# Attention scores of the first batch on six PSUM banks at once, last keys behind the sums, and w_in split by GpSimd alone

## The chip, the cores and the metric

One core of one Trainium2 chip runs the kernel. The time is the device time of one launch in microseconds (us). A profiled execution also has a span, from its first to its last instruction.

## What is computed

Attention with capped scores, followed by a feed-forward layer. The shapes are 4 batches, 12 heads, 448 rows, head size 64; then 1792 tokens of width 768 and a hidden width of 2048. All is float32.

```python
def _attn_ref(q, k, v, cap):
    scale = 1.0 / np.sqrt(q.shape[-1])
    scores = scale * np.matmul(q, k.transpose(0, 1, 3, 2))
    scores = cap * np.tanh(scores / cap)
    scores = scores - np.max(scores, axis=-1, keepdims=True)
    attn = np.exp(scores)
    attn = attn / (np.sum(attn, axis=-1, keepdims=True) + 1e-09)
    return np.matmul(attn, v)

def _moe_ref(x, w_in, w_out, s, b):
    h = x @ w_in
    r = np.maximum(h, 0.0)
    g = s * (r * r) + b
    return g @ w_out
```

`x` is the attention's output with the 12 heads side by side (448 rows a batch, 768 columns).

## The kernel before

**Pairs of heads.** Heads are taken two at a time: p = 0 to 23, six pairs for each batch. The 448 keys of a head are three full tiles of 128 and a rest of 64; the rests of both heads share one tile through `k_ab`. So a pair has seven score tiles of 128x448 (TILES): four in the first group (key tiles 0 and 1 of both heads), three in the last (key tile 2 of both, and the shared rest, number AB). TensorE writes them into the four banks of `scores`; the last group uses banks 0 to 2 again, and so has to wait until ScalarE has taken the first (`last_scores`, L268). ScalarE makes the tanh of a group from PSUM into `e` (`first_tanh`, `last_tanh`) and then the exponential in place (`exponential`). `e` has two slots, p % 2.

**Product and sums.** `values(p)` (L278) multiplies by v into bank 0 of `first_banks(p)`, which for the first six pairs is in turn `pv` and `hid`. VectorE adds the seven tiles of `e` into `e_sum` (L479, L486, and L490 twice for the shared rest, 64 partitions each). In batch 0 TensorE then sums over the partitions with a matrix of ones (`sums`, L295, into bank 1 of the same pair of banks), and VectorE turns the result (L496), adds the guard (L498), inverts (L501), spreads it (L503), multiplies the product by it (L539, `x_done`) and splits x into `x_hi` (L544) and `x_lo` (L546) for products in the fp32r format. From pair 6 on VectorE does the sums itself (`invert`).

**Order on each engine.** Each engine goes through its own program in order; waits stand in front of single instructions. Of batch 0, TensorE's order per step is `first_scores(p+1)`, `values(p)`, `last_scores(p+1)`, `sums(p)`. VectorE's is two casts of w_in (L468), `invert_first(p)`, `scale_pair(p)`, `add_first_e(p+1)`, `add_last_e(p+1)`. From pair 6 on the hidden layer of the batch before (`hidden_chunk`, three matmuls each, L320 to L322) fills TensorE between scores and values; its first chunk waits for the product of pair 5 to be scaled (`x_done`, L312), since that product stood in `hid`. The last stage is the second layer (L334 to L336).

**w_in.** It comes in 24 pieces of 128x512 through the four slots of `work`, SyncE starting two loads per step in batch 0 behind the loads of q and k (`load_qk` waits until the scores of an earlier pair are done), the rest in batch 1. VectorE casts a piece into `w_hi` (L468); GpSimd subtracts that from the piece into `w_lo` (L637); then the slot is free.

Of the kernel before, what the change touches and what calls it, by code (L numbers as in the profile page):

```python
# [12 lines left out]
P = 128  # L13
DM = H * D
FULL = S // P
# [5 lines left out]
PAIRS = H // 2  # L21
ALL = B * PAIRS

G1 = 2 * (FULL - 1)
G2 = 3
TILES = G1 + G2
AB = TILES - 1
VT = 2 * FULL + 2

PIECE = 512  # L30
# [14 lines left out]
def attention_ffn(nc, q_k, v, cap, w_in, w_out, s, b, y_t):  # L45
    hidden = nc.dram_tensor("hidden_scratch", (B - 1, JT, P, S), F32).ap()
    ctx = ExitStack()
    with ctx:
# [91 lines left out]
            if n > 0:  # L140
                eng.wait_ge(semaphore, n)

        def first_banks(p):

            return hid if p % 2 else pv

        def pv_out(p):
            return first_banks(p)[:, 0, 0:S] if p < PAIRS else pv[:, p % 2, 0:S]

        def tiles_in(first, last):  # L150

# [19 lines left out]
        def _(sp):  # L171
            def load_qk(p):
                i = p % QK_SLOTS
                batch, c = divmod(p, PAIRS)
                reach(sp, scores_done, 2 * (p - QK_SLOTS + 1))
                sp.dma_start(qk[:, i].rearrange("p a n -> p (a n)"), q_k[batch, c]).then_inc(qk_in[i], 16)
                sp.dma_start(k_ab[0:D, i, 0:D], q_k[batch, c, 0:D, S + FULL * P:]).then_inc(qk_in[i], 16)
                sp.dma_start(k_ab[D:P, i, D:P], q_k[batch, c, D:P, S + FULL * P:]).then_inc(qk_in[i], 16)
# [74 lines left out]
        def _(pe):  # L253
            def first_scores(p):
                i = p % QK_SLOTS
                pe.wait_ge(qk_in[i], 48 * (p // QK_SLOTS + 1))

                reach(pe, tanh_done, 2 * p)
                for t in range(FULL - 1):
                    for head in range(2):  # L260
                        rows = slice(head * D, (head + 1) * D)
                        last = nc.tensor.matmul(scores[:, 2 * t + head, 0:S], qk[rows, i, 1, t * P:(t + 1) * P],  # L262
                                                qk[rows, i, 0, :], start=True, stop=True)
                last.then_inc(scores_done, 1)

            def last_scores(p):
                i = p % QK_SLOTS
                pe.wait_ge(tanh_done, 2 * p + 1)  # L268
                if p == 0:
                    pe.wait_ge(zeros_ready, 4)  # L270
                nc.tensor.matmul(scores[:, 2, 0:S], k_ab[:, i, :], qk[:, i, 0, :], start=True, stop=True)  # L271
                for head in range(2):
                    rows = slice(head * D, (head + 1) * D)
                    last = nc.tensor.matmul(scores[:, head, 0:S], qk[rows, i, 1, (FULL - 1) * P:FULL * P],  # L274
                                            qk[rows, i, 0, :], start=True, stop=True)
                last.then_inc(scores_done, 1)

            def values(p):  # L278
                i, of = p % QK_SLOTS, p % 2
                out = pv_out(p)  # L280
                pe.wait_ge(v_in[i], 48 * (p // QK_SLOTS + 1))
                pe.wait_ge(exp_done, 2 * (p + 1))

                reach(pe, x_done, p - 1)
                for t in range(FULL + 1):
                    for head in range(2):
                        rows = slice(head * D, (head + 1) * D)

                        tile = (head * FULL + t) * D if t < FULL else (2 * FULL + head) * D
                        of_e = 2 * t + head if t < FULL else AB  # L290
                        last = nc.tensor.matmul(out[rows], v_sb[:, i, tile:tile + D], e[:, of, of_e, :],  # L291
                                                start=t == 0, stop=t == FULL)
                last.then_inc(pv_done, 1)

            def sums(p):  # L295
                out = first_banks(p)
                pe.wait_ge(e_sum_done, 4 * (p + 1))
                reach(pe, sums_read, p - 1)
                for head in range(2):
                    rows = slice(head * D, (head + 1) * D)  # L300
                    last = nc.tensor.matmul(out[rows, 1, 0:S], ones[:], e_sum[:, head, :], start=True, stop=True)
                last.then_inc(sums_done, 1)

            def hidden_chunk(batch, chunk):
# [4 lines left out]
                    reach(pe, relu_done, n - 1)  # L309
                if n == 0 and c == 0:  # L310

                    pe.wait_ge(x_done, PAIRS)  # L312
                if batch == 0 and c == 0 and j % JPP == 0:
                    pe.wait_ge(w_in_hi, CT * (j // JPP + 1))
                    pe.wait_ge(w_in_lo, CT * (j // JPP + 1))
# [26 lines left out]
            pe.wait_ge(ones_ready, 1)  # L342
            for _ in range(WARM_UP):
                nc.tensor.matmul(pv[0:D, 0, 0:D], ones[:], ones[:], start=True, stop=True)  # L344
            first_scores(0)
            last_scores(0)
            for p in range(PAIRS):
                first_scores(p + 1)
                values(p)
                last_scores(p + 1)  # L350
                sums(p)

            for p in range(PAIRS, ALL):
                batch, c = divmod(p, PAIRS)
# [23 lines left out]
        def _(act):  # L378
            def first_tanh(p):
                of = p % 2  # L380
                act.wait_ge(scores_done, 2 * p + 1)

                reach(act, pv_done, p - 1)
                reach(act, e_sum_done, 4 * (p - 1))
                nc.scalar.activation(e[:, of, 0:G1, :], scores[:, 0:G1, 0:S], ACT.Tanh, scale=tanh_scale  # L385
                                     ).then_inc(tanh_done, 1)

            def last_tanh(p):
                act.wait_ge(scores_done, 2 * p + 2)
                nc.scalar.activation(e[:, p % 2, G1:TILES, :], scores[:, 0:G2, 0:S], ACT.Tanh, scale=tanh_scale  # L390
                                     ).then_inc(tanh_done, 1)

            def exponential(p, group):
                tiles = slice(0, G1) if group == 0 else slice(G1, TILES)
                act.wait_ge(tanh_done, 2 * p + group + 1)
                nc.scalar.activation(e[:, p % 2, tiles, :], e[:, p % 2, tiles, :], ACT.Exp, scale=cap_c  # L396
                                     ).then_inc(exp_done, 1)

# [22 lines left out]
            nc.scalar.activation(const[:, 6:7], abs_cap, ACT.Exp, scale=-1.0).then_inc(guard_done, 1)  # L421
            act.wait_ge(guard_done, 1)
            nc.scalar.mul(guard_c, const[:, 6:7], GUARD).then_inc(guard_done, 1)
            for p in range(PAIRS + 1):
                first_tanh(p)
                exponential(p, 0)
                last_tanh(p)
                exponential(p, 1)

            for p in range(PAIRS, ALL):  # L430
                batch, c = divmod(p, PAIRS)
# [30 lines left out]

        @block.vector
        def _(dve):
            def w_in_high(piece):
                f, c = divmod(piece, CT)
                dve.wait_ge(w_in_in[piece % 4], 16 * (piece // 4 + 1))
                nc.vector.tensor_copy(w_hi[:, f * JPP:(f + 1) * JPP, c * P:(c + 1) * P],  # L468
                                      work[:, piece % 4, :].rearrange("p (j n) -> p j n", n=P)
                                      ).then_inc(w_in_hi, 1)  # L470

            def add_first_e(p):
                dve.wait_ge(exp_done, 2 * p + 1)

                if p <= PAIRS:
                    reach(dve, sums_done, p)
# [4 lines left out]

            def add_last_e(p):
                of = p % 2
                dve.wait_ge(exp_done, 2 * p + 2)
                dve.wait_ge(e_sum_done, 4 * p + 1)
                nc.vector.tensor_tensor(e_sum[:], e_sum[:], e[:, of, 4:6, :], ALU.add).then_inc(e_sum_done, 1)  # L486
                dve.wait_ge(e_sum_done, 4 * p + 2)
                for head in range(2):
                    rows = slice(head * D, (head + 1) * D)
# [3 lines left out]
            def invert_first(p):  # L493

                dve.wait_ge(sums_done, p + 1)
                nc.vector.transpose(turned[:, 0, :], first_banks(p)[:, 1, 0:S]).then_inc(sums_read, 1)  # L496
                dve.wait_ge(sums_read, p + 1)
                nc.vector.tensor_scalar(recips[:, 0, :], turned[:, 0, :].rearrange("p (n i) -> p n i", i=BLOCK)[:, :, 0],  # L498
                                        guard_c, None, ALU.add).then_inc(inverse_done, 1)
# [75 lines left out]
            dve.wait_ge(const_step, 4)  # L575
            dve.sem_inc(const_ready, 1)
            dve.wait_ge(guard_done, 2)
            w_in_high(0)
            w_in_high(1)
            add_first_e(0)  # L580
            add_last_e(0)
            for p in range(PAIRS):
                if p + 1 < PAIRS:
                    w_in_high(2 * p + 2)
                    w_in_high(2 * p + 3)
                invert_first(p)
                scale_pair(p)
                add_first_e(p + 1)
                add_last_e(p + 1)
            invert(PAIRS)  # L590

            for p in range(PAIRS, ALL):
                batch, c = divmod(p, PAIRS)
                if batch == 1 and c < 4:
                    for piece in range(12 + 3 * c, 15 + 3 * c):
                        w_in_high(piece)
                if p + 1 < ALL:
                    add_first_e(p + 1)
                for j in tiles_in(SHARE * c, SHARE * c + 8):
# [26 lines left out]
        def _(pool):  # L626
# [6 lines left out]
            for piece in range(PIECES):  # L633
                f, c = divmod(piece, CT)
                of = slice(f * JPP, (f + 1) * JPP), slice(c * P, (c + 1) * P)
                pool.wait_ge(w_in_hi, piece + 1)
                nc.gpsimd.tensor_tensor(w_lo[:, of[0], of[1]], work[:, piece % 4, :].rearrange("p (j n) -> p j n", n=P),  # L637
                                        w_hi[:, of[0], of[1]].bitcast(F32), ALU.subtract).then_inc(w_in_lo, 1)


# [26 lines left out]
```

## Time and profile before

| | us |
|---|---|
| median of 3 runs | 658.17 |
| the runs | 658.17, 658.07, 3653.71 |
| the profiled execution's own time | 658.21 |
| its span | 656.4 |
| TensorE (PE) busy | 644.7 (98% of the span) |
| VectorE (DVE) busy | 339.0 (52%) |
| ScalarE (ACT) busy | 247.2 (38%) |
| GpSimd (POOL) busy | 36.7 (6%) |

The granted TensorE clock is 0.999 of full speed over the span. In the profile a line such as L479 is a line of the kernel; "PE" is matmul, "PEld" TensorE's weight load, "SPq" the queue of SyncE that issues transfers. Behind a row, in brackets, stands how long the engine was idle before it and what ended that. Several instructions of one group that follow each other are merged into one row with their count.

### The profile page before, as it was taken

Reading aid. Unit: us, or ns where it says so; the run is one execution under the profiler, and the core shown is the slowest. Engines: PE = TensorE matmul, PEld = TensorE weight load, DVE = VectorE, ACT = ScalarE, POOL = GpSimd, SP = SyncE. Lnnn points to the kernel's source line nnn. Section 1 sums busy time; section 2 is a strip of 40 time slices with the busy share of each in tenths; the row PEclk is TensorE's granted clock in tenths of the full one; section 3 lists DMA queues with packets and bytes.
Section 4 is the critical chain, followed back from the end, with each engine's and each line's share of the span. In section 5 each row is a group of like instructions: output and inputs, shape, how many; then the busy total and the mean of one; then the engine's idle time right before and its main releaser. Section 6 shows DMA issues by size and latency. Waiting matters only on the chain.

```text
span 656.4 us, 7953 instructions
## 1 busy us (share of the span) xinstructions
PE 644.7 (98%) x3098; PEld 494.9 (75%) x3098; DVE 339.0 (52%) x611; ACT 247.2 (38%) x255; POOL 36.7 (6%) x32
## 2 busy tenths in 40 slices
PE   7999999999999999999999999999999999999998
PEld 4333666666666666666667999999999999999997
DVE  2798977798666666676676423322332121113111
ACT  5777444444444444444440323222322121213110
POOL 2331321210000000000000000000000000000000
PEclk9999999999999999999999999999999999999999
DMA  7543143324222222222111411123152233215002
GB/s 217 169 145 108 37 123 119 106 76 132 86 87 73 86 87 72 87 87 72 57 43 42 159 48 49 49 72 109 43 191 62 57 128 90 64 28 183 1 0 85
DMA packets 38101, 57.94 MB, mean 88 GB/s; under 512 B 11440, under 2 KB 29872, under 8 KB 38064
## 3 DMA queue, kind: packets, MB, share of 16 engines
q1 hardware_dynamic: 37632, 57.43, 28.0%
q8 instruction: 25, 0.41, 0.3%
q14 instruction: 12, 0.10, 0.1%
q10 hardware_dynamic: 432, 0.00, 0.0%
HBM read 40.90 MB, written 16.52 MB: 87 GB/s over the span
## 4 chain that ended last, share of the span: by engine, by line
PE 94%; DVE 4%; ACT 1%; issue 1%; DVEq 0%
PE hid L320 13%; PE hid L322 12%; PE hid L321 12%; PE pv L291 9%; PE scores L334 8%; PE scores L335 8%; PE scores L336 8%; PE scores L262 5%; PE pv L334 4%; PE pv L335 4%; PE pv L336 4%; PE scores L274 3%; PE scores L271 2%; PE pv L344 1%; DVE e_sum L490 1%; DVE e_sum L486 1%
## 5 line engine op out<-in xcount | busy, mean ns | idle before, releaser
L320 PE MATMUL hid<-x_hi,w_hi 128*128 128x448 f32 x384 | 143.9, 375 | 0.3 <-DVE xt L539 0.3
L322 PE MATMUL hid<-x_hi,w_lo 128*128 128x448 f32 x384 | 140.3, 365 | 0.0
L321 PE MATMUL hid<-x_lo,w_hi 128*128 128x448 f32 x384 | 140.2, 365 | 0.0
L320 PEld LDWEIGHTS hid<-x_hi,w_hi 128*128 128x128 f32 x384 | 72.1, 188 | 29.3 <-issue 23.1
L334 PE MATMUL scores<-x_hi,w_hi 128*128 128x448 f32 x256 | 93.5, 365 | 0.0
L335 PE MATMUL scores<-x_lo,w_hi 128*128 128x448 f32 x256 | 93.5, 365 | 0.0
L336 PE MATMUL scores<-x_hi,w_lo 128*128 128x448 f32 x256 | 93.5, 365 | 0.0
L557 DVE SCALAR_TENSOR_TENSOR x_lo<-e,const,x_hi 128x448 fp32r<-128x448 f32 x48 | 32.1, 683 | 103.8 <-ACT x_hi L410 103.8
L396 ACT ACTIVATE e<-e,const 128x1792 f32<-128x1792 f32 (+1 forms) x48 | 77.0, 1604 | 1.6
L322 PEld LDWEIGHTS hid<-x_hi,w_lo 128*128 128x128 f32 x384 | 72.1, 188 | 5.7
L321 PEld LDWEIGHTS hid<-x_lo,w_hi 128*128 128x128 f32 x384 | 72.2, 188 | 5.2
L410 ACT ACTIVATE x_hi<-e,const 128x448 fp32r<-128x448 f32 x48 | 31.3, 669 | 104.5 <-PE pv L336 104.5
L291 PE MATMUL pv<-e,v_sb 128*64 128x448 f32 x336 | 67.8, 545 | 0.0
L406 ACT ACTIVATE hidden_sb<-hid 128x448 f32<-128x448 f32 x48 | 25.9, 540 | 87.7 <-PE hid L322 84.6
L385 ACT ACTIVATE e<-scores,const 128x1792 f32<-128x1792 f32 x24 | 42.2, 1758 | 44.1 <-PE scores L262 44.1
L291 PEld LDWEIGHTS pv<-e,v_sb 128*64 128x64 f32 x336 | 22.2, 136 | 42.6 <-issue 42.6
L335 PEld LDWEIGHTS scores<-x_lo,w_hi 128*128 128x128 f32 x256 | 48.1, 188 | 3.8
L334 PEld LDWEIGHTS scores<-x_hi,w_hi 128*128 128x128 f32 x256 | 48.1, 188 | 3.8
L336 PEld LDWEIGHTS scores<-x_hi,w_lo 128*128 128x128 f32 x256 | 48.1, 188 | 3.8
L486 DVE TENSOR_TENSOR e_sum<-e_sum,e 128x896 f32<-128x896 f32 x24 | 26.2, 1090 | 46.8 <-ACT e L396 46.2
L390 ACT ACTIVATE e<-scores,const 128x1344 f32<-128x1344 f32 x24 | 33.2, 1382 | 44.3 <-PE scores L274 44.3
L552 DVE SCALAR_TENSOR_TENSOR work<-work,const 128x448 f32<-128x448 f32 x16 | 11.0, 685 | 70.0 <-ACT work L406 70.0
(67 smaller groups left out, 721.3 us busy)
## 6 DMA issues: line engine op xcount, KB each, us to landing
qk<-q_k SPq DMA_DIRECT2D x24, 448.0 KB, 3.3
hidden_scratch<-hidden_sb SPq DMA_DIRECT2D x48, 224.0 KB, 2.0
e<-hidden_scratch SPq DMA_DIRECT2D x48, 224.0 KB, 2.8
work<-w_in SPq DMA_DIRECT2D x24, 256.0 KB, 4.1
e<-w_out SPq DMA_DIRECT2D x16, 384.0 KB, 3.1
y_t<-qk SPq DMA_DIRECT2D x24, 224.0 KB, 2.0
v_sb<-v SPq DMA_DIRECT2D x24, 192.0 KB, 2.4
k_ab<-q_k SPq DMA_DIRECT2D x48, 16.0 KB, 3.0
```

Of the source, the lines that this page charges most:

```text
L262: last = nc.tensor.matmul(scores[:, 2 * t + head, 0:S], qk[rows, i, 1, t * P:(t + 1) * P], qk[rows, i, 0, :], start=True, stop=True)
L291: last = nc.tensor.matmul(out[rows], v_sb[:, i, tile:tile + D], e[:, of, of_e, :], start=t == 0, stop=t == FULL)
L320: nc.tensor.matmul(out, w_hi[:, j, w], x_hi[:, batch % 2, c, :], start=c == 0, stop=False)
L321: nc.tensor.matmul(out, w_hi[:, j, w], x_lo[:, batch % 2, c, :], start=False, stop=False)
L322: last = nc.tensor.matmul(out, w_lo[:, j, w], x_hi[:, batch % 2, c, :], start=False, stop=c == CT - 1)
L334: nc.tensor.matmul(y_acc(c), w_hi[:, j, w], ring(x_hi, n), start=j == 0, stop=False)
L335: nc.tensor.matmul(y_acc(c), w_hi[:, j, w], ring(x_lo, n), start=False, stop=False)
L336: last = nc.tensor.matmul(y_acc(c), w_lo[:, j, w], ring(x_hi, n), start=False, stop=j == JT - 1)
L385: nc.scalar.activation(e[:, of, 0:G1, :], scores[:, 0:G1, 0:S], ACT.Tanh, scale=tanh_scale).then_inc(tanh_done, 1)
L390: nc.scalar.activation(e[:, p % 2, G1:TILES, :], scores[:, 0:G2, 0:S], ACT.Tanh, scale=tanh_scale).then_inc(tanh_done, 1)
L396: nc.scalar.activation(e[:, p % 2, tiles, :], e[:, p % 2, tiles, :], ACT.Exp, scale=cap_c).then_inc(exp_done, 1)
L486: nc.vector.tensor_tensor(e_sum[:], e_sum[:], e[:, of, 4:6, :], ALU.add).then_inc(e_sum_done, 1)
```

## The change

- `EARLY` is 7: for pairs 0 to 6 the scores have three groups in place of two, and `groups(p)` counts them. Tiles of key tiles 0 and 1 go to the four banks of `scores` (`early_first`), those of key tile 2 to the two banks of `hid` (`early_second`), the shared rest to bank 0 of `hid` once ScalarE has taken the second group (`early_ab`).
- `pv` and `hid` no longer take turns. Product and sums of pairs 0 to 5 all stand in `pv`, so `values(p)` waits for `x_done` of pair p-1, and `sums(p)` for `sums_read` of pair p-1.
- TensorE's order per step is `early_first(p+1)`, `early_second(p+1)`, `values(p)`, `sums(p)`, `early_ab(p+1)`.
- ScalarE makes six activations a pair in place of four: tanh of 4 tiles, tanh of 2, exp of 4, exp of 2, tanh of 1, exp of 1.
- VectorE's adds of the shared rest wait for the third exponential. Its 24 casts of w_in are gone; GpSimd makes them, each in front of its subtraction.
- The first hidden chunk waits for the last tanh of pair 6 in place of `x_done` of pair 5.

```diff
+EARLY = PAIRS + 1
-        def first_banks(p):
-            return hid if p % 2 else pv
+        def groups(p):
+            return 3 * min(p, EARLY) + 2 * max(p - EARLY, 0)
...
+            def early_first(p):
+                pe.wait_ge(qk_in[p % QK_SLOTS], 48 * (p // QK_SLOTS + 1))
+                if p > 0:
+                    pe.wait_ge(tanh_done, groups(p - 1) + 1)
+                early_tiles(p, range(FULL - 1), scores)
+            def early_second(p):
+                reach(pe, tanh_done, groups(p))
+                early_tiles(p, range(FULL - 1, FULL), hid)
+            def early_ab(p):
...
+                pe.wait_ge(tanh_done, groups(p) + 2)
+                nc.tensor.matmul(hid[:, 0, 0:S], k_ab[:, i, :], qk[:, i, 0, :], start=True, stop=True
+                                 ).then_inc(scores_done, 1)
...
-                pe.wait_ge(exp_done, 2 * (p + 1))
-                reach(pe, x_done, p - 1)
+                pe.wait_ge(exp_done, groups(p + 1))
+                reach(pe, x_done, p if p <= PAIRS else p - 1)
...
-                reach(pe, sums_read, p - 1)
+                reach(pe, sums_read, p)
...
-                    pe.wait_ge(x_done, PAIRS)
+                    pe.wait_ge(tanh_done, groups(EARLY))
...
-            first_scores(0)
-            last_scores(0)
+            early_first(0)
+            early_second(0)
+            early_ab(0)
             for p in range(PAIRS):
-                first_scores(p + 1)
+                early_first(p + 1)
+                early_second(p + 1)
                 values(p)
-                last_scores(p + 1)
                 sums(p)
+                early_ab(p + 1)
...
-            for p in range(PAIRS + 1):
+            for p in range(EARLY):
                 first_tanh(p)
+                early_second_tanh(p)
                 exponential(p, 0)
-                last_tanh(p)
                 exponential(p, 1)
+                early_ab_tanh(p)
+                exponential(p, 2)
...
                 nc.vector.tensor_tensor(e_sum[:], e_sum[:], e[:, of, 4:6, :], ALU.add).then_inc(e_sum_done, 1)
+                dve.wait_ge(exp_done, groups(p + 1))
...
-                if p + 1 < PAIRS:
-                    w_in_high(2 * p + 2)
-                    w_in_high(2 * p + 3)
                 invert_first(p)
...
             for piece in range(PIECES):
...
+                pool.wait_ge(w_in_in[piece % 4], 16 * (piece // 4 + 1))
+                nc.gpsimd.tensor_copy(w_hi[:, of[0], of[1]], source).then_inc(w_in_hi, 1)
                 pool.wait_ge(w_in_hi, piece + 1)
```

In TensorE's program the place between the scores of pair 1 and those of pair 2 reads so before (L262 is `first_scores`, L291 `values`, L271 and L274 `last_scores`, L301 `sums`):

```order
L262 MATMUL scores<-qk 128x448 [waits tanh_done,qk_in1]
L262 MATMUL scores<-qk 128x448 x3
L291 MATMUL pv<-e,v_sb 64x448 [waits exp_done,v_in0]
L291 MATMUL pv<-e,v_sb 64x448 x7
L271 MATMUL scores<-qk,k_ab 128x448 [waits tanh_done]
L274 MATMUL scores<-qk 128x448 x2
L301 MATMUL pv<-e_sum,ones 64x448 [waits e_sum_done]
L301 MATMUL pv<-e_sum,ones 64x448
```

And of the change (L275 is `early_tiles`, L324 `values`, L333 `sums`, L298 `early_ab`):

```order
L275 MATMUL scores<-qk 128x448 [waits tanh_done,qk_in1]
L275 MATMUL scores<-qk 128x448 x3
L275 MATMUL hid<-qk 128x448 [waits tanh_done]
L275 MATMUL hid<-qk 128x448
L324 MATMUL pv<-e,v_sb 64x448 [waits exp_done,v_in0]
L324 MATMUL pv<-e,v_sb 64x448 x7
L333 MATMUL pv<-e_sum,ones 64x448 [waits e_sum_done]
L333 MATMUL pv<-e_sum,ones 64x448
L298 MATMUL hid<-qk,k_ab 128x448 [waits tanh_done]
```

The sums have moved ahead of the shared rest's product, and key tile 2 has moved ahead of the values.

GpSimd's program, at the first two pieces of w_in, reads so in the change (before it was the TENSOR_TENSOR rows alone):

```order
L674 CAST w_hi<-work 128x4x128 [waits w_in_in0,zeros_ready]
L676 ISA
L676 TENSOR_TENSOR w_lo<-work,w_hi 128x4x128 [waits w_in_hi]
L674 CAST w_hi<-work 128x4x128 [waits w_in_in1]
L676 TENSOR_TENSOR w_lo<-work,w_hi 128x4x128 [waits w_in_hi]
```

A cast stands ahead of each subtraction and waits for the transfer, where before only VectorE waited for it.

## Rows read from the trace of the kernel before

**Rows 1.** Windows: us, then busy us of PE (x count) and other engines.
```profile
66.30:656.40 590.10, 586.95 (x2822) 471.68 (x2822) 292.23 (x530) 200.93 (x224) 19.05 (x12) 1.00 0.26 80
```

**Rows 2.** Chain of waits, pair 3 and the start of the hidden layer: start us, us, what.
```profile
46.33 0.99 PE hid L301 x4
47.35 0.66 DVE turned L496
48.04 0.24 DVE recips L498
49.26 0.64 DVE xt L539
49.92 0.40 DVE x_hi L544
50.89 1.10 DVE e_sum L479
52.08 1.10 DVE e_sum L486
53.21 0.62 DVE e_sum L490
...
66.34 0.47 PE hid L320
```

**Rows 3.** Timeline, VectorE: start us, us, engine, line, operation, idle before.
```profile
10.19 0.43 DVE L468 CAST w_hi<-work 128x512 fp32r<-128x512 f32 x1 [3.52 <-DMA work<-w_in]
...
21.57 0.65 DVE L496 STREAM_TRANSPOSE turned<-pv 128x448 f32<-128x448 f32 x1 [3.26 <-PE pv L301]
...
46.31 0.76 DVE L468 CAST w_hi<-work 128x512 fp32r<-128x512 f32 x2
...
63.75 0.65 DVE L496 STREAM_TRANSPOSE turned<-hid 128x448 f32<-128x448 f32 x1 [1.07 <-PE hid L301]
```

**Rows 4.** Timeline, TensorE, pair 0's values to sums, and the scores of pair 7.
```profile
15.49 3.23 PE L291 MATMUL pv<-e,v_sb 128*64 128x448 f32 x16
18.65 1.02 PE L271 MATMUL scores<-qk,k_ab 128*128 128x448 f32 x2
...
20.55 0.97 PE L301 MATMUL pv<-e_sum,ones 128*64 128x448 f32 x4
...
64.26 1.77 PE L262 MATMUL scores<-qk 64*128 64x448 f32 x8 [0.55 <-ACT e L390]
```

**Rows 5.** Timeline, ScalarE, pair 0.
```profile
8.43 1.75 ACT L385 ACTIVATE e<-scores,const 128x1792 f32<-128x1792 f32 x1 [1.24 <-PE scores L262]
10.22 1.79 ACT L396 ACTIVATE e<-e,const 128x1792 f32<-128x1792 f32 x1
12.26 1.38 ACT L390 ACTIVATE e<-scores,const 128x1344 f32<-128x1344 f32 x1 [0.25 <-PE scores L274]
```

**Rows 6.** Timeline, VectorE beside GpSimd at 29 and at 77 us.
```profile
29.23 2.62 POOL L637 TENSOR_TENSOR w_lo<-work,w_hi 128x512 fp32r<-128x512 f32 x2 [8.56 <-DVE w_hi L468]
30.66 1.22 DVE L498 TENSOR_SCALAR recips<-turned,const 128x14 f32<-128x14 f32 x1
...
76.59 4.94 POOL L637 TENSOR_TENSOR w_lo<-work,w_hi 128x512 fp32r<-128x512 f32 x3 [18.95 <-DVE w_hi L468]
78.21 2.17 DVE L479 TENSOR_TENSOR e_sum<-e 128x896 f32<-128x896 f32 x1
```

**Rows 7.** Timeline of SyncE's queue, and the landing of w_in pieces (tile work, 0 to 66 us).
```profile
20.66 0.33 SPq L176 DMA_DIRECT2D qk<-q_k  x1
22.18 1.06 SPq L192 DMA_DIRECT2D work<-w_in  x2
...
DMA to landing us min/median/max: 3.0/4.0/5.1
```

**Rows 8.** Timeline, GpSimd's small fills at the start.
```profile
0.27 0.11 POOL L660 MEMSET const-float32-1.0<- 128x1 f32 x1
...
0.74 0.25 POOL L628 MEMSET k_ab<- 64x192 f32 x1 [0.29 <-POOLq L660]
```

## What the change should do to the time

> **What bounds the kernel now.** I read the windows first. From 66.3 us to the end TensorE is busy 586.95 of 590.10 us [rows 1]: nothing the change touches is waited for there, and the total can only move by moving the start of that stage, the first hidden matmul at 66.34 us [rows 2]. A gain or loss in batch 0 passes one to one into the span.
>
> The chain of waits says what sets 66.34. From pair 1 on it stays on VectorE and leaves it only for the sums: sums on TensorE at 46.33, then turning, guard, inverse, product, x_hi, x_lo, and the adds of the next pair from 50.89, the last about 53.8 to 54.5 [rows 2]. I call S(p) the start of the turning of pair p. VectorE's own work is 3.54 us from S to the first add (47.35 to 50.89) and 3.6 us of adds; then TensorE's sums take 1.05. Together 8.2 us a pair; S(3) = 47.35 and S(5) = 63.75 are two such cycles apart [rows 2, 3]. The two casts of w_in (0.76 us) lie inside VectorE's wait for the sums, 46.31 to 47.07, with the sums back at 47.35 [rows 2, 3]. Taking them off VectorE therefore saves nothing in a steady cycle. The first turning is different: S(0) = 21.57 after 3.26 us of idling, because the sums stood behind the last scores, 18.65 to 20.55 [rows 3, 4].
>
> **The order of TensorE and ScalarE, with GpSimd left aside.** ScalarE: 448 more columns cost 0.37 us (1.75 against 1.38) [rows 5], so the tanh of two tiles is 1.01 and of one tile 0.64, and the exponentials 0.03 more each. Pair 0: tanh 8.43 to 10.2, second tanh to 11.2, exp to 13.05, second exp to 14.1, rest's tanh to 14.8, its exp to 15.5. TensorE's key tile 2 of pair 1 waits for that tanh at 14.8 and ends at 15.8; values of pair 0 take 3.16 (15.49 to 18.65 [rows 4]), to 18.95; sums follow at once, and S(0) = 19.95, 1.6 us earlier than 21.57.
>
> From there VectorE cycles at 8.2 as before if the others keep up. TensorE's work per pair is 1.77 + 0.95 + 3.16 + 0.95 + 0.95 = 7.8 us [rows 4], key tile 2 taken like the rest's product. Counted from S(p): rest's product until 0.95, first scores until 2.7, key tile 2 until 3.65, values (which now wait for the product of pair p, scaled at 2.55, and so don't wait) until 6.8, sums when VectorE has added at 7.15. So 0.35 us are to spare. ScalarE has seven microseconds of work in 8.2. Thus S(1) = 28.15 and S(5) = 60.95 against 63.75: 2.8 us gained, 1.6 at the start and the other 1.2 from the delay at 30.66 (below), its follow-up and the first cycle's waits.
>
> At the end a part is given back. Before, S(5) to the hidden layer took 66.34 - 63.75 = 2.6 us. Now TensorE has after the sums: rest's product (0.95), ScalarE's tanh of it (0.7 with the hand-overs), first scores of pair 7 (1.77 [rows 4]), 3.5 us in all. Chunk 5, which needs x_lo of pair 5 at S + 3.54, comes five chunks later and is covered. Hidden layer at 64.45: **1.9 us earlier**. That is the sum without GpSimd.
>
> **GpSimd's casts.** Here I expect the gain to be lost. Rows 6 show what VectorE and GpSimd do to each other. The guard's TENSOR_SCALAR takes 1.22 us at 30.66 where it takes 0.24 elsewhere [rows 2, 6], and ends just as GpSimd's second subtraction does (31.85). The add at 78.21 takes 2.17 beside a running subtraction, and 1.10 alone; GpSimd's three take 4.94 in place of three times 1.31, so it waits too. Turning, reciprocal and the product from PSUM show no such stretch. So one of the two stands still until the other's instruction ends, for these kinds: guard, cast, x_lo and all adds. A subtraction (1.31) that got in first costs VectorE up to 1.1, so the last 0.2 of it doesn't block. The page "SBUF — State Buffer" of the Trainium skill (section "Who interferes with whom") has this as an exclusive lock, for VectorE instructions in a two-port mode or with two SBUF inputs against GpSimd instructions that read SBUF. This case's trace agrees for the subtraction (1.22 against 0.24, 2.17 against 1.10); by that rule a one-input cast blocks as well, which no row here shows, and it speaks against this change.
>
> Before, GpSimd had two subtractions a pair, started by VectorE's own cast and so lying mostly in its wait for the sums. Now it has two casts and two subtractions, started by the transfer.
>
> A cast on GpSimd is in no row. Below: a fill costs 0.11 for one element and 0.25 for 192 [rows 8], 0.73 ns each, so 0.48 us for 512 written elements. Above: the two-input subtraction, 1.31. On VectorE a cast of 512 is 0.38 [rows 3] and a two-input x_lo about 0.57, 0.65 for 512; the ratio 0.58 gives 0.76, and I take **0.7**, blocking 0.5. The Trainium skill's "GPSIMD Engine Reference", section "Elementwise — side-by-side cycle accounting", gives 1.03 cycles an element at 1.2 GHz for light bodies, by which 512 elements are an estimated 0.44 us and 0.55 with the fill's 0.11; the sum below would then be about 1 us less.
>
> Step by step, with pieces 0 and 1 in by 10.2 to 10.8 [rows 3]:
> - *Pair 0.* GpSimd is busy 10.2 to 14.2. The first add, ready at 13.05, runs 14.0 to 15.1. Then they alternate: cast 15.1, add 15.6 to 16.7, subtraction 16.7, first half add 17.8 to 18.4, cast 18.4, second half add 18.9 to 19.5. Sums: S(0) = 20.6, 0.65 late.
> - *Pair 1.* Pieces 4 and 5 are there. x_hi waits 0.2 for a cast, x_lo 1.1 for a subtraction; adds start at 25.45. The next pieces are issued after the loads of q and k, 1.5 us behind the released scores (20.66 to 22.18), and land 4.0 later [rows 7]: S + 0.9 + 1.5 + 4.0, here 27.0. One cast (0.5) and one subtraction (1.1) get in before the half adds. S(1) = 20.6 + 8.2 + 2.9 = 31.7.
> - *Pairs 2 to 4.* Landing at S + 6.4 falls into the half adds (5.86 to 7.15): the cast gets in ahead of the second, 0.5. The subtraction and the second piece fall into the wait for the sums and beside turning, reciprocal and product. 8.7 a pair: S(4) = 57.8.
> - *Pair 5.* No new piece: S(5) = 66.0, hidden layer at 69.5.
>
> That is 3.2 us later than 66.34. Later pieces are split in batch 1 beside hidden matmuls; the cover there is TensorE's unbroken work [rows 1], and w_in is needed six pieces at a time, the next ones tens of microseconds on, so nothing is added. Span 656.4 + 3.2 = 659.6; the profiled run's own time was 658.21, 1.8 above its span and equal to the median of 658.17 within 0.05. Forecast **661.4 us**, 0.5% slower, which the bound of 2% (about what a measurement of this kernel can tell from no change) calls the same.
>
> **Rivals.**
> - *Faster by up to 2 us (656.3 to 658.1).* The place is the arrival of the pieces against the half adds. If they land after S + 7.15 (landing 4.8 or more; the row has up to 5.1 [rows 7]), or a cast doesn't block, the cost falls away: casts block in seven places, 3.5 us, leaving 657.9; with no collision at all 656.3. For it: the reordering gains 1.9 on every path. Against: four pieces are in hand at once in pair 0.
> - *Casts near the subtraction's price (666 to 671).* At 1.27 the seven places cost 0.57 more each, 4 us, and GpSimd works 5.2 of 8.2 us, so guard and x_hi are caught in three pairs, 1 us each: 668.5. Also if pieces land in 3.0 to 3.5 us, the subtraction precedes the second half add, 1.1 in each of three pairs: 664.7.
> - *TensorE becomes the bound.* Spare are 0.35 us a pair; if single-buffered `pv` or the rest's tanh costs more, say 0.6, then 0.25 x 5 = 1.3 us: 657.6 without collisions, hidden under them otherwise.
>
> **How the numbers follow.** Forecast with its variants (659 to 665): 0.5. Faster side or level (656 to 658.9): 0.28. Slow casts (665 to 671.3): 0.18. Beyond 671.3: 0.04. The range 655.9 to 667.5 leaves out the upper part of the slow casts. Faster by over 2% would need 13 us out of a stage of 66 whose VectorE work stays: 0.01. Slower by over 2% (671.3): 0.04. Same: 0.95.
>
> **What the changed profile would show.** First turning at 20.6 (about 19.95 means pair 0 had no collision). GpSimd's cast near 0.7 where VectorE is idle. Adds and x_lo of 1.6 to 2.2 us in pairs 0 and 1, one half add of 1.1 in later pairs. Turnings 8.7 apart in pairs 2 to 4 and 8.2 for the last. First hidden matmul at 69.5, and 590 us from there to the end. If half adds are never stretched, the forecast is wrong towards faster; if the hidden stage itself grows, the whole argument is.

## The result: 0.9% slower, and where the time went

| | before | changed |
|---|---|---|
| median, us | 658.12 | 664.0 |
| the runs, us | 658.07, 658.08, 658.17, 3653.71 | 661.73, 661.99, 666.0, 666.96 |
| ratio to before (95% interval) | | 1.0088 (1.0059 to 1.0118) |
| profiled execution: its time and span, us | 658.21, 656.4 | 661.73, 659.7 |

One launch of the kernel before took 3653.71 us, for which nothing here has an explanation; without it the median would be 658.08. The four runs of the changed kernel fall into two pairs. The mean granted TensorE clock is 0.997 in the two near 662 and 0.992 in the two near 666.5. The profiled execution is the 661.73 one; what the other pair has more is a question of its own, taken up in the experiments.

First the windows view of the changed kernel, in the columns of [rows 1] (us, busy of PE, PEld, DVE, ACT, POOL, then granted clock, DMA share, GB/s): batch 0, then the 110 us behind it. (Here and below, PEld stands between PE and DVE.)

```profile
0.00:69.50 69.50, 56.48 (x276) 23.29 (x276) 47.82 (x69) 47.48 (x45) 35.48 (x42) 0.98 0.54 163
69.50:180.00 110.50, 110.50 (x518) 74.22 (x517) 85.92 (x159) 53.23 (x45) 17.67 (x15) 1.00 0.30 93
```

From the first hidden matmul to the end are 659.7 - 69.62 = 590.1 us, before 656.4 - 66.34 = 590.1. TensorE is busy for 586.96 us of them, before for 586.95 [rows 1]. All of the 3.3 us arise in batch 0, while GpSimd is busy there for 35.5 us, where it was 17.7 before.

VectorE's timeline of the changed kernel (columns as in [rows 3]); L540 is the turning, L542 the guard, L590 x_lo, L522 and L529 the adds, L534 the two half adds:

```profile
12.73 2.13 DVE L522 TENSOR_TENSOR e_sum<-e 128x896 f32<-128x896 f32 x1 [6.00 <-ACT e L444]
16.16 2.47 DVE L534 TENSOR_TENSOR e_sum<-e_sum,e 64x448 f32<-64x448 f32 x2
20.14 0.65 DVE L540 STREAM_TRANSPOSE turned<-pv 128x448 f32<-128x448 f32 x1 [1.51 <-PE pv L333]
23.20 1.58 DVE L590 TENSOR_TENSOR x_lo<-xt,x_hi 128x448 fp32r<-128x448 f32 x1
27.08 1.57 DVE L534 TENSOR_TENSOR e_sum<-e_sum,e 64x448 f32<-64x448 f32 x2
29.73 0.65 DVE L540 STREAM_TRANSPOSE turned<-pv 128x448 f32<-128x448 f32 x1 [1.08 <-PE pv L333]
30.41 1.30 DVE L542 TENSOR_SCALAR recips<-turned,const 128x14 f32<-128x14 f32 x1
36.71 2.45 DVE L534 TENSOR_TENSOR e_sum<-e_sum,e 64x448 f32<-64x448 f32 x2
40.23 0.65 DVE L540 STREAM_TRANSPOSE turned<-pv 128x448 f32<-128x448 f32 x1 [1.08 <-PE pv L333]
46.15 1.27 DVE L534 TENSOR_TENSOR e_sum<-e_sum,e 64x448 f32<-64x448 f32 x2
48.50 0.65 DVE L540 STREAM_TRANSPOSE turned<-pv 128x448 f32<-128x448 f32 x1 [1.08 <-PE pv L333]
49.18 0.64 DVE L542 TENSOR_SCALAR recips<-turned,const 128x14 f32<-128x14 f32 x1
57.17 0.65 DVE L540 STREAM_TRANSPOSE turned<-pv 128x448 f32<-128x448 f32 x1 [1.08 <-PE pv L333]
66.20 0.65 DVE L540 STREAM_TRANSPOSE turned<-pv 128x448 f32<-128x448 f32 x1 [1.07 <-PE pv L333]
```

GpSimd's rows in the same kernel, at the first cast, at three of these places, and at the first cast of the last cycle:

```profile
10.06 0.61 POOL L674 CAST w_hi<-work 128x512 fp32r<-128x512 f32 x1 [8.14 <-DMA work<-w_in]
30.41 1.26 POOL L676 TENSOR_TENSOR w_lo<-work,w_hi 128x512 fp32r<-128x512 f32 x1
37.15 1.52 POOL L676 TENSOR_TENSOR w_lo<-work,w_hi 128x512 fp32r<-128x512 f32 x1
49.19 0.61 POOL L674 CAST w_hi<-work 128x512 fp32r<-128x512 f32 x1
64.04 0.61 POOL L674 CAST w_hi<-work 128x512 fp32r<-128x512 f32 x1 [3.70 <-DMA work<-w_in]
```

These rows are to be read in pairs. A guard of 1.30 us at 30.41, and a subtraction of 1.26 at the same instant. Half adds of 2.45 at 36.71 in place of 1.27, and a subtraction at 37.15. A guard of 0.64 at 49.18 in place of 0.23, and a *cast* of 0.61 at 49.19: a one-input cast on GpSimd blocks as well. The undisturbed half adds at 46.15 take 1.27. The turnings (L540) come at 20.14, 29.73, 40.23, 48.50, 57.17 and 66.20, so the cycles are 9.59, 10.50, 8.27, 8.67 and 9.03 us; before they were 8.2 in the undisturbed cycle. The 10.50 is 8.25 and the two large losses behind the turning at 29.73, 1.07 at the guard and 1.18 at the half adds.

The groups of the lines view, 0 to 69.6 us, give the sum (busy us, mean ns of one):

```profile
L534 DVE TENSOR_TENSOR e_sum<-e_sum,e 64x448 f32<-64x448 f32 x12 | 10.4, 868 | 0.8
L542 DVE TENSOR_SCALAR recips<-turned,const 128x14 f32<-128x14 f32 x6 | 4.3, 720 | 0.2
L590 DVE TENSOR_TENSOR x_lo<-xt,x_hi 128x448 fp32r<-128x448 f32 x5 | 4.1, 817 | 0.2
```

The same groups of the kernel before, 0 to 66.3 us:

```profile
L490 DVE TENSOR_TENSOR e_sum<-e_sum,e 64x448 f32<-64x448 f32 x12 | 7.4, 620 | 0.4
L546 DVE TENSOR_TENSOR x_lo<-xt,x_hi 128x448 fp32r<-128x448 f32 x5 | 3.1, 626 | 0.2
L498 DVE TENSOR_SCALAR recips<-turned,const 128x14 f32<-128x14 f32 x6 | 2.4, 399 | 0.2
```

In these three groups alone VectorE stands 3.0 + 1.0 + 1.9 = 5.9 us longer. Not all of it delays the hidden layer: the last guard (1.30 us at 66.89) comes behind the last sums.

TensorE (columns as in [rows 4]) shows at the start what I had not expected; the rows below the dots are the end of batch 0:

```profile
11.09 1.65 PE L298 MATMUL hid<-qk,k_ab 128*128 128x448 f32 x2 [2.09 <-ACT e L429]
12.68 2.76 PE L275 MATMUL scores<-qk 64*128 64x448 f32 x8
...
67.92 1.77 PE L265 MATMUL scores<-qk 64*128 64x448 f32 x8 [0.82 <-ACT e L434]
69.62 0.47 PE L352 MATMUL hid<-x_hi,w_hi 128*128 128x448 f32 x1
```

Eight matmul records that take 1.77 elsewhere take 2.76 after TensorE had been idle for 2.09 us. The windows of the changed kernel give the clock there:

```profile
10.00:12.00 2.00, 0.91 (x2) 0.33 (x2) 0.00 (x0) 2.00 (x3) 1.86 (x3) 0.82 0.91 289
12.00:14.00 2.00, 2.00 (x5) 0.84 (x6) 1.27 (x1) 2.00 (x3) 1.83 (x3) 0.50 0.77 229
14.00:16.00 2.00, 2.00 (x10) 0.72 (x6) 1.90 (x2) 1.26 (x3) 1.03 (x1) 0.83 0.99 322
```

0.50 is the lower of the clock's two levels, 1.2 GHz.

### The profile page after: what moved, and what is told of

Its sections match the earlier page's. It is cut to its first block, busy times and chain, and to the rows that moved or that the text cites. A ratio compares the mean times of both kernels' runs of the same rounds, so it can differ in the third digit from the quotient of the medians.

```text
span 659.7 us, 7992 instructions
## 1 busy us (share of the span) xinstructions
PE 643.6 (98%) x3098; PEld 495.0 (75%) x3098; DVE 336.2 (51%) x587; ACT 248.5 (38%) x269; POOL 53.2 (8%) x56
## 4 chain that ended last, share of the span: by engine, by line
PE 92%; DVE 5%; ACT 1%; issue 1%; DMA 1%; SPq 0%; DVEq 0%
PE hid L352 13%; PE hid L354 12%; PE hid L353 12%; PE pv L324 9%; PE scores L367 8%; PE scores L368 8%; PE scores L366 8%; PE scores L265 4%; PE pv L367 4%; PE pv L368 4%; PE pv L366 4%; PE scores L307 2%; PE scores L304 2%; DVE e_sum L534 1%; PE scores L275 1%; PE pv L333 1%
## 5 line engine op out<-in xcount | busy, mean ns | idle before, releaser
L444 ACT ACTIVATE e<-e,const 128x1792 f32<-128x1792 f32 (+3 forms) x55 | 78.3, 1437 | 1.3
L324 PE MATMUL pv<-e,v_sb 128*64 128x448 f32 x384 | 77.5, 545 | 0.4 <-DVE xt L583 0.4
L324 PEld LDWEIGHTS pv<-e,v_sb 128*64 128x64 f32 x384 | 25.6, 136 | 49.0 <-issue 49.0
L529 DVE TENSOR_TENSOR e_sum<-e_sum,e 128x896 f32<-128x896 f32 x24 | 26.7, 1111 | 59.2 <-ACT e L444 58.5
L366 PE MATMUL pv<-x_hi,w_hi 128*128 128x448 f32 x128 | 46.8, 365 | 0.0
L367 PE MATMUL pv<-x_lo,w_hi 128*128 128x448 f32 x128 | 46.7, 365 | 0.0
```

The source lines that it names most:

```text
L366: nc.tensor.matmul(y_acc(c), w_hi[:, j, w], ring(x_hi, n), start=j == 0, stop=False)
L367: nc.tensor.matmul(y_acc(c), w_hi[:, j, w], ring(x_lo, n), start=False, stop=False)
```

## Experiments

Two theories stood against each other. **Collision:** the new order gains about 2 us, and GpSimd's casts and subtractions, now let off by the transfers, stop VectorE in the chain that sets the cycle. **Order:** the single-buffered `pv` and the rest's product behind the sums cost more than they bring, and the stretched rows are beside the point. All ratios below are against the kernel before, measured on the same chip in the same job.

### x1: the casts back on VectorE

```diff
             for p in range(PAIRS):
+                if p + 1 < PAIRS:
+                    w_in_high(2 * p + 2)
+                    w_in_high(2 * p + 3)
                 invert_first(p)
...
-                pool.wait_ge(w_in_in[piece % 4], 16 * (piece // 4 + 1))
-                nc.gpsimd.tensor_copy(w_hi[:, of[0], of[1]], source).then_inc(w_in_hi, 1)
```

The edit also puts back VectorE's casts of pieces 0 and 1 and, in batch 1, those of pieces 12 to 23, which are not printed here.

> The changed kernel with one part undone: VectorE makes the 24 casts of w_in again, at the places of the kernel before; the new order of TensorE and ScalarE stays. Theory (exclusion of VectorE and GpSimd eats the gain): GpSimd's subtractions again start inside VectorE's wait for the sums, so first turning stays at 20.1 us, turnings are 8.2 to 8.4 apart, the hidden layer starts at 64.6 to 65.5, and the time is 656.5 to 657.5 us. Rival (the new order itself costs, by single-buffered pv or by the rest's product behind the sums): turnings stay about 9 apart and the time stays at 661 or more.

Measured: 656.06 us (655.79 to 656.93, 8 runs), ratio 0.996 (0.9946 to 0.9974), a little under the range I had expected. VectorE's timeline of x1, against the casts in [rows 3]:

```profile
43.87 0.76 DVE L518 CAST w_hi<-work 128x512 fp32r<-128x512 f32 x2
44.91 0.65 DVE L547 STREAM_TRANSPOSE turned<-pv 128x448 f32<-128x448 f32 x1 [0.28 <-PE pv L333]
53.17 0.65 DVE L547 STREAM_TRANSPOSE turned<-pv 128x448 f32<-128x448 f32 x1 [0.28 <-PE pv L333]
```

Turnings 8.27 apart, the two casts again inside the wait for the sums. The order rival is out: with the same order and the casts where they were, the kernel is 2 us *faster* than before. Of the eight runs the six with clock 1.0 lie at 655.8 to 656.2 and the two with 0.997 at 656.8 and 656.9. The profiled one is of the two (656.84), so its first turning, 20.10, is late: in x3, at full clock, it is 19.07.

### x2: GpSimd's split alone

```diff
-                if p + 1 < PAIRS:
-                    w_in_high(2 * p + 2)
-                    w_in_high(2 * p + 3)
                 invert_first(p)
...
+                pool.wait_ge(w_in_in[piece % 4], 16 * (piece // 4 + 1))
+                nc.gpsimd.tensor_copy(w_hi[:, of[0], of[1]], source).then_inc(w_in_hi, 1)
```

> The kernel before with the other part alone: GpSimd casts and subtracts w_in, the order of TensorE and ScalarE is that of before. Theory of the exclusion: adds, x_lo and the guard are stretched by 0.4 to 1.2 us in each pair, first turning stays near 21.6, the hidden layer starts at 70 to 72, the time is 662 to 664 us. Rival (GpSimd's casts cost only in the new order, since there the pieces arrive at the half adds): 658 to 659 us.

Measured: 669.71 us (667.74 to 672.28, 4 runs), ratio 1.0163 (1.0132 to 1.0194). Direction and place are as the collision theory says, but the price is 11.6 us, where I expected 4 to 6. TensorE in this kernel:

```profile
41.52 1.76 PE L301 MATMUL pv<-e_sum,ones 128*64 128x448 f32 x4 [3.17 <-DVE e_sum L490]
43.21 3.36 PE L262 MATMUL scores<-qk 64*128 64x448 f32 x8
46.49 3.79 PE L291 MATMUL hid<-e,v_sb 128*64 128x448 f32 x16
```

VectorE is late by its collisions, TensorE waits 3.17 us for the sums, and then runs at the lower clock: sums 1.76 in place of 0.97, scores 3.36 in place of 1.77. The slow sums hold the next turning back by 0.79 us, and those at 71.27, which take 1.53 behind a wait of 1.93, by about 0.55. That is 1.3 of the 9.6 us by which this run's span is above 656.4; the slow scores and values did not delay VectorE's next adds. The rest is the collisions, 1.2 to 2.7 us a cycle (the turnings are 10.09, 11.69, 9.86, 9.44 and 10.21 apart, where 8.2 is undisturbed), against the 0.4 to 1.2 us for an instruction that I had counted on. The clock does not explain the spread of the four runs: 668.06 and 672.28 both have a mean of 0.992. The parts don't add: the order alone is worth -2.1 us, the split alone +11.6, both together +5.9.

### x3: GpSimd only writes

```diff
-                nc.gpsimd.tensor_copy(w_hi[:, of[0], of[1]], source).then_inc(w_in_hi, 1)
+                nc.gpsimd.memset(w_hi[:, of[0], of[1]].bitcast(F32), 0.015625).then_inc(w_in_hi, 1)
...
-                nc.gpsimd.tensor_tensor(w_lo[:, of[0], of[1]], source,
-                                        w_hi[:, of[0], of[1]].bitcast(F32), ALU.subtract).then_inc(w_in_lo, 1)
+                nc.gpsimd.memset(w_lo[:, of[0], of[1]].bitcast(F32), 0.0).then_inc(w_in_lo, 1)
```

> The changed kernel, but GpSimd fills w_hi and w_lo with constants in place of cast and subtraction (so the feed-forward layer's result is left out; loads, semaphores and their order stay). GpSimd then reads nothing from SBUF. Theory: no VectorE instruction is stretched; first turning 20.1, turnings 8.2 apart, the hidden layer at 64.6, the time 656.5 us: the price of the order alone. Rival 1 (the order costs): turnings more than 8.5 apart with no stretched instruction. Rival 2 (GpSimd's writes block too): stretched instructions of up to 0.5 us are left and the time lies between 657 and 660.

Measured: 656.53 us (655.84 to 657.85, 10 runs), ratio 0.9968 (0.9955 to 0.9981); span of the profiled execution 654.3. VectorE's timeline of x3, and two of GpSimd's fills:

```profile
19.07 0.65 DVE L540 STREAM_TRANSPOSE turned<-pv 128x448 f32<-128x448 f32 x1 [2.72 <-PE pv L333]
41.69 1.27 DVE L534 TENSOR_TENSOR e_sum<-e_sum,e 64x448 f32<-64x448 f32 x2
44.03 0.65 DVE L540 STREAM_TRANSPOSE turned<-pv 128x448 f32<-128x448 f32 x1 [1.07 <-PE pv L333]
52.30 0.65 DVE L540 STREAM_TRANSPOSE turned<-pv 128x448 f32<-128x448 f32 x1 [1.07 <-PE pv L333]
52.98 0.47 DVE L542 TENSOR_SCALAR recips<-turned,const 128x14 f32<-128x14 f32 x1
42.39 0.52 POOL L674 MEMSET w_hi<- 128x512 f32 x1 [6.13 <-DMA work<-w_in]
52.90 0.52 POOL L676 MEMSET w_lo<- 128x512 f32 x1
```

With the loads and their order kept and GpSimd reading nothing from SBUF, no add and no x_lo is stretched, also not where a fill runs beside it (42.39); the turnings are 8.26 to 8.36 apart, and 8.50 behind the stretched guard. What is left of the second rival is the guard, 0.47 at 52.98 in place of 0.23, ending with the fill of 52.90: GpSimd's writes stop that instruction, not the adds. The page "SBUF — State Buffer" of the Trainium skill, section "Who interferes with whom", draws this line: a VectorE instruction with two SBUF inputs contends only with a GpSimd instruction that reads, while one in a two-port mode, which a TENSOR_SCALAR can enter, contends without that condition. Here the trace agrees on the adds (1.27 us beside writes), and the guard behaves like the second case; its mode is not in the trace. The span is 656.4 - 654.3 = 2.1 us shorter than before. The cleaner measure of the order alone is x1, 2.1 us by its median, since x3 also takes VectorE's casts and all of GpSimd's reads away; x3's median is 1.6 us under that of before.

### x4 and x7: is the upper pair of runs the clock?

x4 is the changed kernel with a filled first wait:

```diff
             early_second(0)
+            for _ in range(12):
+                nc.tensor.matmul(pv[0:D, 0, 0:D], ones[:], ones[:], start=True, stop=True)
             early_ab(0)
```

> The changed kernel with 12 small 64x64 matmuls of ones into the unused pv in TensorE's wait of 2.1 us at 9.0 to 11.1. In the changed kernel the matmuls from 11.1 on ran slow (the rest's product 1.65 in place of 1.02, the scores 2.76 in place of 1.77) and the runs fall into two groups, 661.7 to 662.0 with a mean granted clock of 0.997 and 666.0 to 667.0 with 0.992. Theory: the idle wait lets the clock fall, for a varying time. Filled, the clock stays at full speed (mean 0.999), all runs lie at 661.3 to 661.8, and the upper group is gone. Rival (the fall has another cause, such as later waits for the sums of up to 2.5 us): the two groups stay.

Measured: 664.6 us (661.34 to 665.69, 6 runs), ratio 1.0076 (1.0051 to 1.01). The idle time at 9 us is down to 0.55 us and with it the slow matmuls there are gone (1.77 again), and yet the runs spread as before, with clocks of 0.991 to 0.997. The theory that this one wait makes the spread is wrong. The first turning of x4, and another place in TensorE's timeline:

```profile
19.56 0.65 DVE L542 STREAM_TRANSPOSE turned<-pv 128x448 f32<-128x448 f32 x1 [1.07 <-PE pv L333]
29.44 1.76 PE L333 MATMUL pv<-e_sum,ones 128*64 128x448 f32 x4 [3.36 <-DVE e_sum L536]
31.13 1.81 PE L298 MATMUL hid<-qk,k_ab 128*128 128x448 f32 x2
```

It is again a wait for the sums behind stretched half adds (2.44 us at 26.94), and a fall of the clock. So x7 fills those too:

```diff
             def sums(p):
-                pe.wait_ge(e_sum_done, 4 * (p + 1))
                 reach(pe, sums_read, p)
+                for _ in range(8):
+                    nc.tensor.matmul(pv[0:D, 1, 0:D], ones[:], ones[:], start=True, stop=True)
+                pe.wait_ge(e_sum_done, 4 * (p + 1))
```

> The changed kernel with the small matmuls of x4, and 8 more of them (about 1.1 us) ahead of every wait for the sums in batch 0. The collisions of VectorE and GpSimd stay. Theory (the upper group of runs, 665 to 667 us, comes from the clock falling in one of the waits of 2 to 2.5 us for the sums): with no idle stretch of TensorE over 1.5 us in batch 0 the clock stays full, all runs lie at 660.5 to 662 us. Rival (the spread comes from where the pieces of w_in arrive, and the clock only follows): runs up to 665 or more are still seen.

Measured: 662.96 us (662.13 to 664.16, 6 runs), ratio 1.0062 (1.0044 to 1.008). No run lies above 664.2, four of six have clock 1.0, and the longest wait of its profile is 2.19 us. Nothing above 664.2 is left in six runs, which speaks for the clock as what makes the upper pair; it is not shown, since the small matmuls also move other things. Both theories were too simple. At clock 1.0 the runs still lie between 662.3 and 663.5, and none reaches the 661.7 of the changed kernel. What spreads them at full clock, most likely where each transfer lands against the adds, was not separated and stays open; so does which wait let the clock fall in the 666 runs, whose traces I don't have. The means give a size: 0.992 over a span of 664.9 is an estimated 10.6 us at the lower level (0.008 x 664.9 / 0.5), 0.997 over 659.7 an estimated 4.0 us. The kernel before has such runs too, though its first four show none: of its launches beside these experiments, 4 of 21 and 7 of 17 lie at 660.5 to 660.6 with a mean clock of 0.995, the others at 658.0 to 658.5 with 0.999 to 1.0.

### x5: the same GpSimd work, at another time

```diff
                 pool.wait_ge(w_in_in[piece % 4], 16 * (piece // 4 + 1))
+                if 2 <= piece < 14:
+                    pool.wait_ge(e_sum_done, 4 * (piece // 2))
```

> The changed kernel, GpSimd still casting and subtracting all of w_in, but for pieces 2 to 13 it also waits until VectorE has made the adds of the pair (two pieces a pair), so that its 3.8 us fall into VectorE's wait for the sums and the turning behind it. Theory (where GpSimd's work falls decides, not that there is more of it): turnings 8.2 to 8.5 apart, no add behind the first two pieces stretched, hidden layer at 65 to 66, time 656.5 to 657.5 us. Rival (4 GpSimd instructions a pair cost wherever they lie, now guard and x_hi): 659 us or more.

Measured: 657.27 us (656.54 to 658.11, 10 runs), ratio 0.9972 (0.9958 to 0.9986). In VectorE's timeline, and one of GpSimd's casts:

```profile
37.93 0.36 DVE L542 TENSOR_SCALAR recips<-turned,const 128x14 f32<-128x14 f32 x1
39.94 0.48 DVE L588 CAST x_hi<-xt 128x448 fp32r<-128x448 f32 x1
45.73 0.65 DVE L540 STREAM_TRANSPOSE turned<-pv 128x448 f32<-128x448 f32 x1 [1.08 <-PE pv L333]
54.20 0.65 DVE L540 STREAM_TRANSPOSE turned<-pv 128x448 f32<-128x448 f32 x1 [1.07 <-PE pv L333]
44.78 0.61 POOL L676 CAST w_hi<-work 128x512 fp32r<-128x512 f32 x1 [4.62 <-DVE e_sum L534]
```

GpSimd makes the same 28 instructions for pieces 0 to 13; those for pieces 2 to 13 are started by the end of the adds in place of the transfer. In the steady cycles they cost 0.13 at the guard and 0.09 at x_hi; turnings are 8.47 to 8.49 apart. One wait takes the kernel from 664.0 to 657.3. When GpSimd's work falls decides, not how much there is.

### x6 and x8: towards a faster kernel

x6 is x1 with the small matmuls of x4, and for the last step of batch 0:

```diff
                 values(p)
+                if p == PAIRS - 1:
+                    early_ab(p + 1)
                 sums(p)
-                early_ab(p + 1)
+                if p < PAIRS - 1:
+                    early_ab(p + 1)
```

> A candidate: VectorE's casts as in x1, the small matmuls of x4 in TensorE's first wait, and for the last step of batch 0 alone the shared rest's product of pair 6 ahead of the sums of pair 5. Theory: the first turning moves from 20.1 to 19.1 us, since no matmul of pair 0 runs at the lower clock; at the end TensorE no longer waits for the tanh of the rest (0.8 us), its product partly hides in the wait for the sums: 1.2 us between the last turning and the hidden layer. Against x1 2.2 us less: 654 us. Rival (the clock falls somewhere else in place of it): 655 to 656 us.

Measured: 654.6 us (654.46 to 654.98, 4 runs), ratio 0.9935 (0.9916 to 0.9955). The last turning is at 61.12 and the first hidden matmul at 62.99, 1.9 us later and not the 1.2 I had expected; in the changed kernel it was 3.4 (66.20 to 69.62). That is 1.5 us, and about all of the gain: the runs lie 1.4 us under those of x1 that have clock 1.0 (656.0 on average). The filled wait has the clock at 0.999 to 1.0 in all four runs.

x8 is x6 with this on VectorE:

```diff
                 invert_first(p)
-                scale_pair(p)
+                scale_pair(p, split=p < PAIRS - 1)
                 add_first_e(p + 1)
                 add_last_e(p + 1)
+                if p < PAIRS - 1:
+                    split_x(p)
```

where `split_x` holds the last two operations of `scale_pair`, x_hi and x_lo.

> x6 with VectorE's x_hi and x_lo of pairs 0 to 4 moved behind the adds of the next pair, into its wait for the sums. Theory (the cycle of batch 0 is VectorE's chain from turning to turning): x_hi and x_lo leave the chain, VectorE has 7.9 us of work a pair and TensorE 7.7, so turnings are 7.9 to 8.0 apart in place of 8.27, 1.5 us less than x6: 652.5 us. Rival (TensorE's order is the bound at 8.2 by its waits for ScalarE): the same time as x6.

Measured: **652.88 us** (652.84 to 653.16, 5 runs), ratio 0.9909 (0.9892 to 0.9926): the fastest of the study. TensorE in x8:

```profile
41.56 0.97 PE L333 MATMUL pv<-e_sum,ones 128*64 128x448 f32 x4 [0.25 <-DVE e_sum L546]
46.18 3.23 PE L324 MATMUL pv<-e,v_sb 128*64 128x448 f32 x16 [0.24 <-DVE xt L595]
49.66 0.97 PE L333 MATMUL pv<-e_sum,ones 128*64 128x448 f32 x4 [0.25 <-DVE e_sum L546]
```

Sums come 8.10 apart, 0.17 less than x1 and x6 and not the 0.3 I had worked out, because the guard takes 0.56 in these pairs: GpSimd's subtractions start later, with the casts, and reach into it. TensorE waits only 0.5 us a pair now, and between 25 and 56 us VectorE no longer waits for the sums. That VectorE sets the cycle is shown by this: taking two instructions out of its chain shortens the cycle until VectorE is busy all the time. The hidden layer starts 2.0 us earlier than in x6 (60.99 against 62.99); the first cycle is the largest part, 7.94 against 8.66.

## Why the prediction was right, and where it was right by chance

Forecast were 661.4 us in a range of 655.9 to 667.5, and "same" within 2%; measured are 664.0 as median, 0.9% slower, and 661.73 in the profiled execution. That the profiled run is so near is in part luck, as the points below show. Point by point:

- **What bounds the kernel.** Right. TensorE's stretch behind batch 0 kept its 590.1 us, and everything hung on the first hidden matmul: forecast 69.5, measured 69.62.
- **The order without GpSimd.** Forecast 1.9 us; x1's median is 2.1 below that of before, x3's span 2.1. The first turning was forecast at 19.95 and was 19.07 in x3: I laid ScalarE's activations of pair 0 end to end at their recorded lengths, while the records overlap by about 0.1 us each where no wait lies between; with a first tanh that began 0.2 earlier in x3 this brought the values in 0.75 us later than they are (15.8 against 15.04 in x3). Most of it came back in the cycles, 8.35 on average in x3 in place of 8.2: the last turning was forecast at 60.95 and was 60.80. The 3.5 us from the last turning to the hidden layer were 3.4.
- **That GpSimd and VectorE exclude each other.** Right, shown in three ways: x1 (work moved away), x3 (no reads), x5 (other time). That a GpSimd cast blocks, which no row of before showed, is seen at 49.18 and 49.19.
- **The price of a cast.** Taken 0.7, measured 0.61 undisturbed; blocking about 0.4 (the guard's 0.64 against 0.23 at 49.18) where I took 0.5. The 0.61 lies between my value and the 0.55 estimated from the figure in the Trainium skill's "GPSIMD Engine Reference", section "Elementwise — side-by-side cycle accounting". My lower bound, 0.48 for a fill of 512, was 0.52 to 0.53 in x3.
- **Which instruction is hit.** Only roughly right. Forecast turnings were 20.6, 31.7, 40.4, 49.1, 57.8 and 66.0; measured 20.14, 29.73, 40.23, 48.50, 57.17 and 66.20. The last agrees by cancelling: cycles of 11.1, 8.7, 8.7, 8.7 and 8.2 were forecast, 9.59, 10.50, 8.27, 8.67 and 9.03 came. The first, too: 19.07 in x3, then 0.5 by collisions (19.56 in x4) and 0.6 by the clock, where the sum had 19.95 and 0.65. Of the hits forecast for pair 1, the one on x_lo came as worked out (1.58 us, the rival instruction a subtraction), but the half adds lost only 0.3 and not 1.6; the large loss, 1.07 at the guard and 1.18 at the half adds, came a pair later, the guard's where I had put the subtraction beside "turning, reciprocal and product" at no cost. The landing time was 4.4 us in the median where I took 4.0.
- **"Pair 5. No new piece."** This step failed. SyncE's loads for the next step, pieces 14 to 16, follow without a wait, and piece 14 is cast at 64.04. The last cycle was 9.03 us (57.17 to 66.20) and not 8.2. Of the 0.8 us more, 0.31 are the half adds (1.58 at 63.55) beside piece 14; 0.39 at the guard (0.62 at 57.85) and 0.08 at x_hi are pieces 12 and 13, still being split then. I had counted the pieces of batch 0's loop and not what SyncE issues right behind it, nor that the guard is open to the pieces of the step before.
- **The clock.** Missing. I had TensorE idle 2 us before `early_ab(0)` in my schedule and did not price it; the matmuls behind it ran at half clock. It costs the profiled run only 0.6 us (first turning 20.14, in x4 19.56), since GpSimd's collisions hold the sums of pair 0 back nearly as long. In x1, the runs with a mean of 0.997 are 0.9 us over those with 1.0. Falls behind later waits are what I hold to be the 4.6 us between the two pairs of runs, on the evidence of x4 and x7; it is not shown, and x2's runs, 4.2 us apart at one mean clock, say that something else of that size varies too. The median's distance from the forecast, 2.6 us, comes from the upper pair, and its cause is open to the same degree.
- **The rivals.** "Faster by up to 2 us" is nearly what x1, x3 and x5 measure, at 656.06, 656.53 and 657.27 against the 656.3 to 658.1 worked out: the rival's mechanism was right, and its condition (GpSimd's work not meeting the half adds) was not met until x5 made it so. Its 3.5 us for seven casts are 3.2 by the sum itself, which has one of them, at x_hi, at 0.2. "Casts near the subtraction's price" is out by the 0.61. "TensorE becomes the bound" did not happen; it waited 0.7 us or more for the sums in each pair from pair 1 on.

## What to carry to other kernels

Work taken off an engine brings nothing if it lay inside that engine's wait; and given to GpSimd, it can stop VectorE in instructions that were never part of the move. Start GpSimd's work from an event of VectorE's own program at which VectorE begins to wait or to run instructions that don't collide, and not from a transfer. And count what a longer wait can do to TensorE's clock: where it fell behind a wait for the sums, in x2 and x4, the sums took 0.8 us more and the next turning came that much later.

## What the hardware showed that was not expected

- After an idle time of TensorE of 2.09 us the granted clock went to 0.50 and was back within 4 us (0.82, 0.50, 0.83 in the windows from 10 to 16 us). After nearly the same wait, 2.10 us in x3, it stayed at full speed, and in x1 six of eight runs have a mean of 1.0 and two 0.997. A wait of this length drops the clock in some executions and not in others. Nor does the length alone tell: behind 1.93 us in x2 (at 71.27) it fell, behind 2.52 us in the changed kernel (at 39.21, sums of 0.97) it did not.
- A GpSimd fill, which reads nothing, left adds with two SBUF inputs at 1.27 us, and stretched the guard's TENSOR_SCALAR from 0.23 to 0.47.
- A cast of 512 columns takes GpSimd 0.61 us and its subtraction 1.26, with less than 0.1 between them (10.06, 10.75).
